# Attention, token mixing and two feed-forward blocks: the order of work at two joints

## What was changed

The diff does six things. The first four weight pieces are loaded ahead of the inputs of the third batch and not behind those of the fourth. The eight early hidden chunks are handed out more slowly over the draining steps, and the last one stands behind the last gather. The last mix split moves behind VectorE's first low half, and the last four spreads and sums move one step on; the first transposes wait for less. Two accumulators change their bank, so that the first output product no longer uses the one of the gather. The Fourier part of batches three and four begins two steps later, and SyncE stores normalised tokens ahead of the load of the same step. The pair sums of token tiles two and three move from GpSimd to VectorE, right ahead of the fold that reads them.

```diff
@@ -52,7 +52,7 @@
 STEPS = GROUPS_ALL * FP
 PASS_STEPS = NG * FP
 PP = 2 * FP
-BEGIN = [PASS_STEPS + at for at in (18, 31, 44, 57)]
+BEGIN = [PASS_STEPS + at for at in (18, 31, 46, 59)]
 SIDE = 17
 
 
@@ -200,7 +200,7 @@
         bank = [pair_bank[:, i, :] for i in range(2)]
         bank += [ctx.enter_context(nc.psum_tensor(f"bank{i}", [P, 512], f32)) for i in range(2, 8)]
         g_bank, xt_bank, o_bank, h_bank, pt_bank = bank[3:]
-        hid_bank, out_bank, side_bank = (bank[0], bank[1]), (bank[2], bank[3], bank[7]), (bank[4], bank[5], bank[6])
+        hid_bank, out_bank, side_bank = (bank[0], bank[1]), (bank[2], bank[5], bank[7]), (bank[4], bank[3], bank[6])
 
         def sem(name):
             return ctx.enter_context(nc.semaphore(name))
@@ -375,10 +375,13 @@
             for g in range(3):
                 sp.dma_start(v3raw[RANK * g:RANK * g + RANK, :], v_mix).then_inc(s_const2, 16)
             for b in range(1, BATCH):
+                if b == 2:
+                    for i in range(RING):
+                        load_piece(i)
                 for h in range(2):
                     load_qk(b, h)
                     load_v(b, h)
-            for i in range(PP):
+            for i in range(RING, PP):
                 load_piece(i)
 
             for s in range(STEPS + 1):
@@ -388,13 +391,13 @@
                     store(group - 1)
                 if f == 0 and 1 <= group <= BATCH:
                     keep_u1(group - 1)
+                if s == PASS_STEPS + 1:
+                    load_tables()
+                dft_step(s)
                 if f == 2 and NG <= group + 1 < GROUPS_ALL:
                     load_u(group + 1)
                 if f == 3 and NG <= group + 1 < GROUPS_ALL:
                     load_res(group + 1)
-                if s == PASS_STEPS + 1:
-                    load_tables()
-                dft_step(s)
             for i in range(2):
                 sp.wait_ge(s_store[i], stored(GROUPS_ALL - 2 + i))
 
@@ -427,19 +430,6 @@
                     r0 = SEQ * b + HALF * side + TT * t
                     nc.gpsimd.dma_start(u2[r0:r0 + TT, :], x2[0:TT, GROUPS * side + t, :]).then_inc(s_u2, 16)
 
-            def pair(b, t):
-
-                pool.wait_ge(s_x2[t], 32 * (b + 1))
-                if t == 2:
-                    pool.wait_ge(s_fold, GROUPS * b + 1)
-                elif b:
-                    pool.wait_ge(s_tun, 2 * GROUPS * (b - 1) + 4)
-                else:
-                    pool.wait_ge(s_clow, 1)
-                for kind, op in ((0, ALU.add), (1, ALU.subtract)):
-                    ins = nc.gpsimd.tensor_tensor(tmp[0:TT, t % 2, kind, :], x2[0:TT, t, :], x2[0:TT, GROUPS + t, :], op)
-                ins.then_inc(s_pair, 1)
-
             def second_tokens(b, t):
 
                 g, x = GROUPS * b + t, x2[0:TT, GROUPS + t, :]
@@ -453,8 +443,6 @@
 
             for b in range(BATCH):
                 load_x2(b)
-                pair(b, 1)
-                pair(b, 2)
                 for t in range(GROUPS):
                     second_tokens(b, t)
                     keep_u2(b, t)
@@ -837,6 +825,19 @@
                                                   x2[0:TT + 1, GROUPS, :], op)
                 ins.then_inc(s_pair0, 1)
 
+            def pair(b, t):
+
+                dve.wait_ge(s_x2[t], 32 * (b + 1))
+                if t == 2:
+                    dve.wait_ge(s_fold, GROUPS * b + 1)
+                elif b:
+                    dve.wait_ge(s_tun, 2 * GROUPS * (b - 1) + 4)
+                else:
+                    dve.wait_ge(s_clow, 1)
+                for kind, op in ((0, ALU.add), (1, ALU.subtract)):
+                    ins = nc.vector.tensor_tensor(tmp[0:TT, t % 2, kind, :], x2[0:TT, t, :], x2[0:TT, GROUPS + t, :], op)
+                ins.then_inc(s_pair, 1)
+
             def channel_fold(b, t):
 
                 g, sl = GROUPS * b + t, t % 2
@@ -948,9 +949,11 @@
                         first_pair(b)
                         channel_fold(b, 0)
                     if o == 2:
+                        pair(b, 1)
                         channel_fold(b, 1)
                         fold_low(b, 0)
                     if o == 3:
+                        pair(b, 2)
                         channel_fold(b, 2)
                         fold_low(b, 1)
                     if o == 4:
@@ -984,7 +987,6 @@
             for n in range(5):
                 dve_step(n, BATCH, False, True)
             take_parts(BATCH - 1, 1)
-            mix_split(BATCH - 1, 1)
             weight_low(2)
 
             for s in range(STEPS):
@@ -996,8 +998,10 @@
                 if group == 0:
                     for i in range(3 + 2 * f, min(5 + 2 * f, PP)):
                         weight_low(i)
-                    if f < CT:
-                        add_u(BATCH - 1, CT + f)
+                    if f == 0:
+                        mix_split(BATCH - 1, 1)
+                    if 1 <= f <= CT:
+                        add_u(BATCH - 1, CT + f - 1)
                 elif s + FP >= PASS_STEPS:
                     q, j = (s + FP) // PASS_STEPS, (s + FP) % PASS_STEPS
                     for i in pieces_at(j) if q < PASSES else ():
@@ -1193,8 +1197,7 @@
                 pe.wait_ge(s_u, CH * (batches_of(group)[1] + 1))
                 if n >= 3:
                     pe.wait_ge(s_turned, n - 2)
-                else:
-                    pe.wait_ge(s_mix, 2 * BATCH)
+                elif n == 2:
                     pe.wait_ge(s_u, CH * BATCH)
                 c0 = GT * group + P * t
                 for c in range(CT):
@@ -1274,8 +1277,8 @@
 
             def before_output(s):
                 group, f = s // FP, s % FP
-                if s < CT:
-                    spread(BATCH - 1, CT + s)
+                if 1 <= s <= CT:
+                    spread(BATCH - 1, CT + s - 1)
                 if group < NG and 3 <= f < 3 + TILES:
                     turn(TILES * group + f - 3)
                 for b in range(BATCH):
@@ -1307,10 +1310,11 @@
             early = [(0, c) for c in range(CT)] + [(1, c) for c in range(CT)]
             for n in range(5):
                 pe_step(n, BATCH, False, True)
-                for s, c in early[n and 2 * n - 1:2 * n + 1]:
+                for s, c in early[(0, 1, 2, 3, 5)[n]:(1, 2, 3, 5, 7)[n]]:
                     hidden_chunk(s, c)
             pe.wait_ge(s_xt_sb, NQ * BATCH)
             gather(BATCH - 1, 1)
+            hidden_chunk(*early[-1])
             for s in range(STEPS):
                 if 1 < s + 1 < STEPS:
                     hidden(s + 1)
```

## The computation

```python
attn = softmax(where(mask, q @ k.T / 8, -1e9)) @ v      # -> x (4, 576, 512)
u  = x + (x.T @ U @ V).T                                 # token mixing of rank 32
x1 = u + relu(u @ w_ch1) @ w_ch2                         # 512 -> 2048 -> 512
u2 = x1 + real(fft(fft(x1, axis=1), axis=2))             # tokens, then channels
un = (u2 - mean) / sqrt(var + 1e-6)
out = u2 + relu(un @ w2_ch1) @ w2_ch2
```

## Where the time went without the edit

| What | Value |
|---|---|
| Time, median of 3 runs | 1014.84 us (1014.39 to 1017.05) |
| Profiled execution: its own time, its span | 1016.31 us, 1014.5 us |
| TensorE busy | 999.5 us (99%) |
| VectorE, ScalarE, GpSimd busy | 426.9, 304.4, 69.1 us |
| TensorE's share of the chain that ended last | 92% |
| Pair sums on GpSimd (L440), 16 of them | 1,378 ns median each, 22.7 us in all |
| The same sum on VectorE (L836, first token tile), 8 of them | 685 ns median each |
| VectorE waiting for tokens from DMA before its pair sum | 3.5 us, 3.3 of them once |
| First weight piece issued; its cast on ScalarE starts | 64.1 us; 92.2 us |

### One profiled run, no edit

One profiled execution on the slowest core, in us unless ns is written; L12 is line 12 of the kernel. 1 busy time (PEld: TensorE's weight loads), 2 busy tenths in 40 slices (PEclk: granted clock), 3 DMA queues, 4 the chain that ended last, 5 costly groups with the idle time before them and its releaser, 6 DMA issues.

```text
span 1014.5 us, 14727 instructions
## 1 busy us (share of the span) xinstructions
PE 999.5 (99%) x5676; PEld 889.5 (88%) x5677; DVE 426.9 (42%) x1212; ACT 304.4 (30%) x724; POOL 69.1 (7%) x96
## 2 busy tenths in 40 slices
PE   9999999999999999999999999999999999999998
PEld 6776878999999999999999889899999999999997
DVE  5886553222223523264737836444223522222221
ACT  6887433112212412121422512213112411111110
POOL 0000000000000000122403303311000000000000
PEclk9998589999999999999999999999999999999999
DMA  9950011221033432403435522431332422202200
GB/s 255 276 147 11 11 55 51 78 78 72 7 120 105 136 125 94 128 13 125 141 105 170 194 89 79 156 110 63 110 135 59 160 94 94 94 1 94 94 32 31
DMA packets 67223, 101.15 MB, mean 100 GB/s; under 512 B 27186, under 2 KB 34834, under 8 KB 67155
## 3 DMA queue, kind: packets, MB, share of 16 engines
q1 hardware_dynamic: 63666, 90.46, 27.7%
q0 software_dynamic: 3200, 9.45, 3.1%
q10 hardware_dynamic: 288, 0.31, 0.1%
HBM read 67.17 MB, written 33.03 MB: 99 GB/s over the span
## 4 chain that ended last, share of the span: by engine, by line
PE 92%; DVE 3%; issue 2%; ACT 1%; DMA 1%; POOL 1%; SPq 0%; DVEq 0%; ACTq 0%; POOLq 0%
PE pair_bank L1163 13%; PE pair_bank L1165 13%; PE pair_bank L1164 13%; PE bank L1186 12%; PE bank L1187 12%; PE bank L1185 12%; PE bank L1058 3%; PE pair_bank L1036 3%; PE bank L1232 2%; PE bank L1046 2%; PE bank L1249 1%; PE bank L1084 1%; PE bank L1260 1%; PE bank L1068 1%; PE bank L1201 1%
## 5 line engine op out<-in xcount | busy, mean ns | idle before, releaser
L795 DVE SCALAR_TENSOR_TENSOR hl<-pair_bank,hh 128x384 fp32r<-128x384 f32 x192 | 106.9, 557 | 519.2 <-ACT hh L542 519.2
L542 ACT ACTIVATE hh<-pair_bank 128x384 fp32r<-128x384 f32 x192 | 94.3, 491 | 625.1 <-PE pair_bank L1165 625.1
L1163 PE MATMUL pair_bank<-uh,w1h 128*128 128x384 f32 x768 | 260.4, 339 | 1.7 <-DVE ul L790 1.7
L1165 PE MATMUL pair_bank<-uh,w1l 128*128 128x384 f32 x768 | 259.1, 337 | 0.0
L1164 PE MATMUL pair_bank<-ul,w1h 128*128 128x384 f32 x768 | 258.2, 336 | 0.0
L1185 PE MATMUL bank<-w2h,hh 128*128 128x512 f32 x576 | 226.7, 394 | 0.9 <-DVE hl L795 0.9
L1187 PE MATMUL bank<-w2h,hl 128*128 128x512 f32 x576 | 227.5, 395 | 0.0
L1186 PE MATMUL bank<-w2l,hh 128*128 128x512 f32 x576 | 227.1, 394 | 0.0
L1163 PEld LDWEIGHTS pair_bank<-uh,w1h 128*128 128x128 f32 x768 | 144.4, 188 | 10.0 <-DVE ul L790 2.1
L1164 PEld LDWEIGHTS pair_bank<-ul,w1h 128*128 128x128 f32 x768 | 144.4, 188 | 7.0
L1165 PEld LDWEIGHTS pair_bank<-uh,w1l 128*128 128x128 f32 x768 | 144.2, 188 | 0.0
(11 more groups left out here) (106 smaller groups left out, 813.9 us busy)
## 6 DMA issues: line engine op xcount, KB each, us to landing
wraw<-w SPq DMA_DIRECT2D x64, 256.0 KB, 3.6
half<-res SPq DMA_DIRECT2D x36, 256.0 KB, 2.1
res<-half SPq DMA_DIRECT2D x12, 768.0 KB, 5.7
u_in<-un_t SPq DMA_DIRECT2D x12, 768.0 KB, 4.7
u_t<-acts SPq DMA_DIRECT2D x4, 1152.0 KB, 5.0
u_in<-u_t SPq DMA_DIRECT2D x6, 768.0 KB, 6.2
mixed<-res SPq DMA_DIRECT2D x18, 256.0 KB, 2.1
x<-mixed POOLq DMA_DIRECT2D x24, 192.0 KB, 5.5
```

The source lines that it names most:

```text
L542: nc.scalar.activation(hh[:, s % 2, :], hid_bank[s % 2][:, 0:GT], ACT.Relu).then_inc(s_hh, 1)
L795: nc.vector.scalar_tensor_tensor(hl[:, s % 2, :], hid_bank[s % 2][:, 0:GT], 0.0, hh[:, s % 2, :].bitcast(f32), ALU.max, ALU.subtract).then ...
L1163: mm(dst, w1h[:, f, c, :], uh[i][:, c, :], start=(c == 0), stop=False)
L1165: ins = mm(dst, w1l[:, f, c, :], uh[i][:, c, :], start=False, stop=(c == CT - 1))
```

## Expected

The prediction took TensorE as the bound, busy 999.5 of 1014.5 us, so only its idle time could be won. 2 us at the end of attention plus 2.5 us in the Fourier part took 1014.8 to 1010.3 us, range 1005.5 to 1014.3.

## Measured

Change in run time: -0.58%.

| | Before | After |
|---|---|---|
| Median | 1014.70 us (20 runs, 1009.9 to 1020.5) | 1010.14 us (20 runs, 1002.9 to 1012.4) |
| Ratio to before, 95% interval | | 0.9942 (0.9928 to 0.9955) |
| Profiled execution: time, span | 1016.31, 1014.5 us | 1004.18, 1002.4 us |
| TensorE's mean granted clock in it | 0.981 | 0.993 |
| First output product, last one start at | 144.6, 1010.4 us | 136.7, 997.2 us |

The profiled execution after is one of the shortest of its 20. Its span is 12.1 us shorter than that of before, the median only 4.6 us. The 20 executions range over 9.5 us, and their mean clock over 0.979 to 0.993; a profile must therefore be split into a part that the clock moves and one that it does not. The size of the gain has some play too: the ratio over all runs, 0.9942, is worth 5.9 us (4.6 to 7.3), the two medians alone differ by 4.6.

The account below looks back on a forecast made before the run.

Parts of the forecast that it names:

- the end of attention: Drain behind the last gather: 1.9 us idle on TensorE plus a 0.7 us transpose wait; 2 us of these counted as won.
- the Fourier part: Third batch meets the splitting of the next pass's weights, TensorE idle 3.4 us; starting two steps later wins 2.5 us.
- about 1 us of waiting: At the group change, 16 sums of 0.69 us more on VectorE, three beside three output sums: this much expected to stay.
- The half clock of the last attention batch: Half clock from 95 to 133 us follows idle 92 to 94 us; loading the weight earlier wins nothing, clock left alone.
- The way to the other side: VectorE's longer queue and late reload stall TensorE 3 us more, attention wins only 1 us: about 1017 us; slower 0.09.

## Afterwards

### Why the prediction was right, and which of its terms were wrong

The forecast of 1010.3 us met a median of 1010.1 us. It was the sum of 2 us for the end of attention and 2.5 us for the Fourier part. The mechanisms were those that it named. The first term fits what the runs show, as far as they can resolve it; the second was too small by about 1 us. That forecast and median agree within 0.2 us is in part luck: by the ratio over all runs the change is worth 5.9 us and not 4.6.

**Main cause: the later start of the third and fourth Fourier batch.** Started two steps later, with SyncE's stores moved ahead of its loads and nothing else changed, the kernel took 1009.1 us against 1014.0, ratio 0.9938 (0.9911 to 0.9965): as much as the whole change with its 0.9942. With the old steps alone put back into the changed kernel, the half clock of attention being filled up by additional matmuls in both, it cost 6.4 us (1009.7 against 1003.3). The prediction named this mechanism: the third batch met the splitting of the next pass's weights on VectorE, and the transform waited for folded input. From 570 to 580 us VectorE was busy 9.96 of 10 us before the change, and 8.59 with the later start alone, where TensorE waits for nothing. The transfers of the weights are not the cause: the slowest between 540 and 600 us took 7.4 us before and 7.1 with the later start, and VectorE waited there for no transfer.

In the crowded stretch the sums on GpSimd made VectorE slower still. The kernel before, VectorE, while two of the sums run on GpSimd from 571.9 to 575.3 us:

```profile
572.38 1.76 DVE L816 TENSOR_TENSOR w1l<-wraw,w1h 128x512 fp32r<-128x512 f32 x1
574.06 1.65 DVE L790 TENSOR_TENSOR ul<-u_in,uh 128x384 fp32r<-128x384 f32 x1
```

A few microseconds earlier the same operations take 0.68 and 0.55 us. But with the old steps and the sums on VectorE TensorE waited 3.1 us all the same, so moving the sums does not clear the stretch.

The prediction counted 2.5 us: of the 3.4 us of idle time at the third batch it let about 1 us stay for the sums on VectorE, and it left out the 0.8 us at the fourth batch. In fact all 4.2 us went in the kernel with the later start alone, and from the first to the last output product it took 860.5 instead of 865.8 us. The start alone won 4.8 us by the medians; less the 1.45 us that the sums cost, the Fourier part won some 3.4 us, an estimate, where 2.5 were counted. Why the products took 5.3 us less and the idle time only 4.2 is open: the clock is 1.00 there in both profiles. In other runs idle time cost more than itself, because the clock fell behind it: with the old start and the sums on VectorE it was 0.75 from 570 to 580 us behind the wait of 3.1 us.

**The sums on VectorE gain nothing beside the later start; they cost 1.45 us.** With them back on GpSimd the changed kernel, the half clock of attention filled up, took 1001.8 instead of 1003.3 us (four executions each, 0.4 us wide). The prediction put about 1 us of waiting on them, and that was right: TensorE shows a wait of 0.6 us at the third batch, and from the first to the last output product it takes 860.5 us with the sums on VectorE and 859.6 with them on GpSimd. It had no term for the end of the program: the tail from the last output product takes 5.2 instead of 4.1 us, and a packet of code is loaded while the last store runs. All three profiles with the sums on VectorE have this packet and none of the other five. That the sums lengthen the tail is shown; that the packet is what does it, and whose code it is, was not tested.

GpSimd's sums do slow VectorE. In the kernel before, the operations of the fold have these durations (ns min/median/max):

```profile
L854 DVE TENSOR_TENSOR fold<-tmp x24: 407/416/1557, 433.2 to 650.1; 96x256 f32<-96x256 f32 x16, 97x256 f32<-97x256 f32 x8
```

The same after the change:

```profile
L855 DVE TENSOR_TENSOR fold<-tmp x24: 412/421/428, 425.0 to 645.2; 96x256 f32<-96x256 f32 x16, 97x256 f32<-97x256 f32 x8
```

The longest went from 1,557 to 428 ns. The Trainium skill, "SBUF — State Buffer", section "Who interferes with whom", says that a VectorE instruction with two SBUF inputs contends with a GpSimd instruction that reads SBUF; the trace agrees, 416 ns in the median and 1,557 at worst, beside a sum on GpSimd. By itself this was not the bottleneck: with the later start VectorE has the slack, and its longest fold of 1,522 ns in that kernel stops TensorE nowhere.

**The end of attention.** The prediction counted 2 us. The idle 1.9 us behind the last gather and the 0.7 us wait of the first transpose are gone from the trace. Alone, the rearranged end took 1013.2 us against 1014.0, ratio 0.9981 (0.9958 to 1.0005): 0.8 us by the medians, 1.9 by the ratio, and not clear of zero at this spread. Where additional matmuls hold the clock through attention, the first output product starts at 135.8 to 136.4 us in three kernels with the new end and at 137.1 us with the old one, 0.7 to 1.3 us earlier. From the first to the 25th output product it takes 35.3 instead of 36.2 us, where the transpose had waited. Together that is 1.6 to 2.2 us, an estimate from one profile of each kernel. The mechanism is shown and the 2 us fit; the time of this part alone stays uncertain.

**The half clock of the last attention batch.** The prediction left it alone, and that was right. The wait that precedes it is unchanged (TensorE's timeline after the change):

```profile
93.88 1.00 PE L1062 MATMUL bank<-v_loc,probs_t 128*96 128x65 f32 x8 [2.30 <-DVE xn_str L703]
```

The product waits 2.30 us; before the change it waited 2.31. The clock then falls to 1.2 GHz, half of 2.4, for a stretch that differs from execution to execution, by the mean clock 14 us in all in the profiled one after ((1 - 0.993) x 1002.4 / 0.5) and 39 before ((1 - 0.981) x 1014.5 / 0.5). The median of the mean clock is 0.984 over 20 executions after and 0.985 over 25 of the kernel before: the gain is not a change of the clock there. The Trainium skill, "TensorE: Matmul & The Clock Gate", section "What's actually happening", says that the clock gate follows the engine's activity and that the number of slow matmuls at a kernel's start differs from run to run of the same kernel; the spread here, 1002.9 to 1012.4 us at clocks of 0.991 and 0.981, is of the same kind, though from a stretch in the middle. A profile alone would have credited the change with 12.1 us.

**The way to the other side**, a slower kernel by VectorE's longer queue and a late reload of the fourth batch's results, did not come. The reload stopped TensorE nowhere: the list of its waits shows 0.6 us at the third batch and none behind. The early weight loads at the end of attention were not run alone; the first weight cast follows ScalarE's exponentials, not a transfer, and the wait behind it kept its length.

The parts run alone, 4.8 us for the start and 0.8 for the end of attention less 1.45 for the sums, add up to 4.2 us by the medians, where the change measured 4.6; by the ratios it is 6.3 and 1.9 less 1.45, or 6.7, against 5.9.

### What to carry to other kernels

Where background work meets a periodic burst on the same engine, moving it by a step or two can be worth more than making it faster: the later start gave 4.8 us with the slow sums still in place. Before trading a helper engine's work against a busier one, run that trade alone with everything else fixed; here it was hidden in a gain and cost 1.45 us. And when executions of one kernel spread with the clock, compare a stretch that the clock does not touch, or hold the clock up in both kernels: four executions of the changed kernel then lay within 0.5 us, where twenty had spread over 9.5.

### What the runs showed of the hardware

Idle time of about 2 us in TensorE was followed by a fall to half clock in more places than expected: with the attention batch filled up, behind the 1.9 us of the drain (0.50 from 138 to 140 us), and behind the waits of the Fourier batches (0.66 from 575 to 580 and from 645 to 650 us in two kernels). It was not so every time: in the profile of the kernel before, the same 1.9 us and the 3.4 us at the third batch passed at a clock of 1.00. With 36 additional matmuls and these idle times removed the mean clock was 1.0 in the profiled execution. A single packet of code, 0.01 MB, during the last store went with 1.1 us at the end of the program; that it is the cause was not tested.
